# A small constant moved to the front of SBUF and padded to 128 bytes, in a kernel of linear attention and two MoE layers

**Profile.** How to read it: one execution, slowest core, us unless ns; L and a number is a source line. 1 busy time by engine, 2 the same in 40 slices (tenths; PEclk the granted TensorE clock), 3 DMA queues, 4 the chain that set the end, 5 groups by cost and what they waited for, 6 DMA issues and landing times.

```text
span 1062.1 us, 25784 instructions
## 1 busy us (share of the span) xinstructions
PE 1022.5 (96%) x11576; PEld 872.4 (82%) x11576; DVE 453.4 (43%) x761; ACT 349.5 (33%) x603; POOL 125.2 (12%) x129
## 2 busy tenths in 40 slices
PE   5699899999999999999999999999999999999998
PEld 5688888787878777899999988888888888888886
DVE  6495867575747573434434423223222222232221
ACT  1445153434342433433435432212212221221222
POOL 2272620202010200200001530000000000000000
PEclk9979899999999999999999999999999999999999
DMA  6631211111112000000002300000000000000000
GB/s 216 244 121 47 83 55 74 61 69 67 63 33 97 23 17 22 31 1 1 2 1 89 130 5 1 4 27 1 30 1 1 30 0 1 30 1 1 30 1 30
DMA packets 15756, 46.21 MB, mean 44 GB/s; under 512 B 2720, under 2 KB 3616, under 8 KB 15648
## 3 DMA queue, kind: packets, MB, share of 16 engines
q1 hardware_dynamic: 15648, 44.58, 11.7%
HBM read 38.67 MB, written 4.72 MB: 41 GB/s over the span
## 4 chain that ended last, share of the span: by engine, by line
PE 92%; DVE 4%; issue 2%; ACT 1%; DMA 0%; ACTq 0%; DVEq 0%
PE h_ps L432 47%; PE acc_ps L447 33%; PE att_ps L355 5%; DVE rkwd L515 2%; PE att_ps L403 2%; PE att_ps L391 1%; PE att_ps L367 1%; PE att_ps L380 1%; PE att_ps L341 1%; DVE A L489 1%; DVE A L501 1%; DMA rkwd<-rkw_in 0%; ACT G L685 0%; DVE G L556 0%; DVE act L548 0%
## 5 line engine op out<-in xcount | busy, mean ns | idle before, releaser
L432 PE MATMUL h_ps<-XS,W_rest 128*128 128x512 f32 x1080 | 258.3, 392 | 0.0
L432 PEld LDWEIGHTS h_ps<-XS,W_rest 128*128 128x128 f32 x1080 | 202.8, 188 | 45.8
L432 PE MATMUL h_ps<-XS,W 128*128 128x384 f32 (+1 forms) x1008 | 231.2, 375 | 5.4 <-issue 4.9
L447 PE MATMUL acc_ps<-G,W 128*128 128x384 f32 (+1 forms) x1008 | 222.5, 365 | 0.0
L556 DVE TENSOR_TENSOR G<-act,G 128x512 fp32r<-128x512 f32 (+1 forms) x184 | 125.3, 681 | 193.2 <-ACT G L685 193.2
L432 PEld LDWEIGHTS h_ps<-XS,W 128*128 128x128 f32 x1008 | 183.8, 193 | 24.7 <-issue 5.7
L447 PEld LDWEIGHTS acc_ps<-G,W 128*128 128x128 f32 x1008 | 183.8, 190 | 19.8
L685 ACT ACTIVATE G<-act 128x512 fp32r<-128x512 f32 (+1 forms) x184 | 109.4, 595 | 195.4 <-PE acc_ps L447 108.6
L551 DVE TENSOR_TENSOR act<-act,h_ps 128x512 f32<-128x512 f32 x72 | 49.5, 688 | 288.7 <-ACT act L674 288.7
L674 ACT ACTIVATE act<-h_ps 128x512 f32<-128x512 f32 x72 | 43.0, 597 | 284.6 <-PE h_ps L432 284.6
L447 PE MATMUL acc_ps<-G,W_rest 128*128 128x512 f32 x540 | 134.1, 393 | 0.8 <-DVE G L556 0.8
(11 more groups left out here) (40 smaller groups left out, 472.8 us busy)
## 6 DMA issues: line engine op xcount, KB each, us to landing
rkwd<-rkw_in SPq DMA_DIRECT2D x16, 768.0 KB, 6.2
rkwd<-rkw_in SPq DMA_DIRECT2D x16, 384.0 KB, 6.8
rkwd<-v_in SPq DMA_DIRECT2D x16, 384.0 KB, 5.9
W_raw<-w_in SPq DMA_DIRECT2D x16, 384.0 KB, 6.1
W_rest_raw<-w_in SPq DMA_DIRECT2D x10, 576.0 KB, 3.6
out<-X SPq DMA_DIRECT2D x18, 256.0 KB, 2.2
X<-Y SPq DMA_DIRECT2D x48, 24.0 KB, 1.9
W_first_raw<-w_in SPq DMA_DIRECT2D x2, 576.0 KB, 4.2
```

Source lines behind the costliest of these rows:

```text
L432: last = nc.tensor.matmul(h_ps[i][:, 0:w], weights(second, f, wp, half * DM + k * P), XS[x_buffer(t)][:, xp, k, 0:w], start=(p == 0 and k ...
L447: last = nc.tensor.matmul(acc_ps[:, k, 0:w], weights(second, f, wp, at + k * P), G[buffer(n)][:, gp, 0:w], start=(f == 0 and p == 0), stop ...
```

**Old kernel.**

| what | before |
|---|---|
| median of three runs | 1067.81 us |
| the profiled execution, its own time | 1063.87 us |
| its span in the profile | 1062.1 us |
| TensorE matmul (PE) busy | 1022.5 us, 96% |
| TensorE weight load (PEld) busy | 872.4 us, 82% |
| VectorE (DVE), ScalarE (ACT), GpSimd (POOL) busy | 453.4, 349.5, 125.2 us |
| chain that ended last: PE, DVE, issue | 92%, 4%, 2% |

**Computes.**

```python
# r, k, v, w: [4, 8, 768, 48]; u: [8, 48]; the MoE layers see 3072 tokens of 384
for t in range(S):
    cur = einsum('bhd,bhe->bhde', u[None] * kt, vt)
    y[:, :, t] = einsum('bhd,bhde->bhe', rt, state + cur)
    state = wt[:, :, :, None] * state + einsum('bhd,bhe->bhde', kt, vt)
x = y.transpose(0, 2, 1, 3).reshape(B * S, H * D)
h = x @ w_in                        # 384 -> 2048
x = (h * clip(h + 3, 0, 6) / 6) @ w_out
out = ((x @ w_a) * (x @ w_b)) @ w_out2     # 384 -> 1536 -> 384
```

**Patch.** The constant `three` (the bias of the first layer's clip) was one float for each partition, allocated behind `X`, `XS0`, `act0` and `G0`, and ahead of all other tensors. It is now allocated first, with 32 floats for each partition. The four tensors that stood ahead of it move up by 128 bytes. All tensors behind it are now preceded by sizes that are multiples of 128 bytes. No instruction is added, removed or reordered; the memset now writes 32 columns, and `hidden_read` still uses column 0.

```diff
+        three = alloc(top, "three", [P, 32])
         X = alloc(top, "X", [P, KT, TOK])
         XS0 = alloc(top, "XS0", [P, 2, KT, TB], f32r)
         act0 = alloc(top, "act0", [P, TB])
         G0 = alloc(top, "G0", [P, 2, TB], f32r)
-        three = alloc(top, "three", [P, 1])
 
 
         with ExitStack() as raw:
             W1_raw = alloc(raw, "W1_raw", [P, NF1, 2, WS1])
```

**Estimate beforehand.** TensorE was taken to bound the MoE tiles. Second-layer savings of 4.3 and 2.2 us (6.5 us) and 4 us in the first layer were taken as 10 us off 1067.8 us: 1058 us, range 1054 to 1074.5 us.

**Outcome.** The kernel now needs 1.1% less time.

The changed kernel takes 1053.64 us (median of five runs, 1053.03 to 1054.37), against 1065.94 us for the kernel before in its own five runs (1063.86 to 1068.16). The ratio is 0.9886, with a 95% interval of 0.9868 to 0.9904, so it is faster by 12.3 us. The profiled execution took 1053.03 us with a span of 1051.1 us; that of before took 1063.87 us with a span of 1062.1 us. So the two traces differ by 11.0 us, and they can be compared stretch by stretch.

What follows compares the result with a forecast made beforehand.

Steps and rivals of the forecast that it cites:

- TensorE bounds the MoE tiles, so only the time of a matmul counts: Second layer: TensorE is busy for the whole stretch at the full clock, so only each matmul's time counts.
- A moving operand that stands off from the weights' alignment is slower by 6.7 ns, and all become as fast as XS1: MoE matmuls: out of XS0 233.3 ns, out of XS1 226.7 ns; XS0 and G0 become as fast as XS1 and G1.
- The prediction's rival: 128-byte-aligned moving operands are slow as such; XS1 and G1 slow too, near 1074 us; slower by over 0.2%: 0.29.
- The other rival: XS1 and G1 are fast by their place far back in SBUF; nothing changes, 1068 us; within 0.2%: 0.21.
- After the change all agree: MoE operands: after the change, moving operands and weights agree in where they begin; no size of its own.
- The second layer loses 6.5 us (4.3 in three blocks, 2.2 in half of the projections): Second layer: three blocks of 12 tiles lose 0.12 us each, half of 72 projections 0.06 us each; 6.5 us.
- The first layer loses 4 us, out of 5.8 us for 48 tiles of 512 columns: First layer: some 48 tiles using XS0 and G0 lose up to 0.12 us each, 5.8 us; counted as 4 us.
- 1067.8 less 10 is 1058 us, at least 1054 us: Whole kernel: about 10 us off 1067.8 us gives 1058 us; the range's lower end is 1054 us.
- the cut in the first layer: First layer: up to 5.8 us counted as 4 us, an estimate, TensorE being busy 97.9 of 100 us among attention steps.

**Why the prediction was right in its direction and wrong in its size.**

The main cause of the measured outcome: in the kernel before, the moving operands `XS0` and `G0` began 32 bytes off the weights, modulo 256 bytes, and each 512-column matmul that read them took 233.3 ns (4.20 us for 18) where the same matmul out of `XS1` or `G1`, 0 bytes off, took 226.7 ns (4.08 us for 18). The change brought that distance to 0, and the 512-column groups of the second layer run at 4.08 and 2.04 us, but for a few beside a change of block (4.09 and 4.12 us). The kernel went from 1065.94 to 1053.64 us, ratio 0.9886 (0.9868 to 0.9904). What shows that it is the distance: with the constant only moved to the front, which leaves every MoE operand 32 bytes past a multiple of 128 but brings the distance to 0, the ratio was 0.9883; with the constant only padded to 128 bytes in its old place, which puts everything on multiples of 128 but leaves a distance of 128, it was 1.0006. Nor is it the place of a buffer: `XS1` began at the same byte, 188672, in the changed kernel, where its groups took 4.08 us, and in a kernel where it was moved alone by 96 bytes, where they took 4.20 to 4.21 us and the whole kernel 1073.85 us.

Point by point:

- *TensorE bounds the MoE tiles, so only the time of a matmul counts.* Right. It was busy for 100 of 100 us in both kernels, with 436 and 443 matmuls in the same 100 us at the full 2.4 GHz (a granted clock of 1.00).
- *A moving operand that stands off from the weights' alignment is slower by 6.7 ns, and all become as fast as XS1.* Right. The prediction's rival, that a moving operand on a multiple of 128 is slow as such, would have given 1074 us, and it is refuted by the changed kernel itself: `XS0` begins at a multiple of 128 in it, and is fast. The other rival, that `XS1` is fast by its place, fell when `XS1` and `G1` alone were moved by 96 bytes: its blocks went from 4.08 to 4.20 us and the kernel to 1.0080 of before.
- *After the change all agree.* This step led to the right end by the wrong reason. The prediction didn't say over how many bytes they have to agree; the change is described as putting everything on multiples of 128. By that reading the padding alone would have brought the gain, and it brought none. The agreement has to hold modulo 256 bytes: distances of 32, 64, 96 and 128 bytes were slow, a distance of 256 bytes was fast (0.9907). The move alone gives a distance of 0, because nothing odd-sized is left between the buffers and the weights; the padding that came with it did nothing (0.9886 with it, 0.9883 without). So the right end was in part luck: a change that did only what the reading asked for, multiples of 128 everywhere, would have gained nothing.
- *The second layer loses 6.5 us (4.3 in three blocks, 2.2 in half of the projections).* Right: 6.55 us between its first and its last hidden group.
- *The first layer loses 4 us, out of 5.8 us for 48 tiles of 512 columns.* Near in the sum, 4.36 us between the two traces, but made up otherwise. The traces are level (0.07 us apart) when the 512-wide tiles begin. The 39 of them that follow among the attention steps gain 2.63 us, 0.07 us each and not 0.12, and the last eight 0.74 us; that makes 3.37 us. The 384-wide tiles after them, which the prediction counted at nothing without a reason, gain the other 0.92 us. One pair of traces can't size the part among the attention steps well: the first 384-wide group behind them began at 450.16, 450.86 and 451.20 us in the three kernels with all distances 0, and between 452.31 and 457.31 us in the other five.
- *1067.8 less 10 is 1058 us, at least 1054 us.* This is the step that failed: the starting point, and the lower bound that hung on it. The start was the median of three runs, 1067.81 us. With two further runs it was 1065.94 us, 1.9 us less, and later sets of 21 and 15 further runs of the same kernel had medians of 1064.62 and 1064.55 us, over 3 us less. The gain was sized nearly right: the sum counted 10 us, the profiled executions differ by 10.8 us, and the 12.3 us between the medians has an interval of about 10 to 14 us. From 1064.6 us, 10 us less is 1054.6 us, within 1 us of the measured 1053.64 us. The prediction doesn't say how it came to 1054 us; that is 13.8 us under its start, room for the whole sum of 12.3 us without the cut in the first layer, and 1.5 us more. The start alone was off by more than that: single runs of the kernel before lay between 1061.86 and 1070.36 us. The changed kernel came out 0.4 us below the bound.

The Trainium skill (SBUF — State Buffer, section "Who interferes with whom") gives TensorE two SBUF read ports, one for the moving operand and one for weight loads, independent of each other, and says that TensorE never waits on anyone. By that rule the distance between the two operands could not matter, and the kernel would have stayed at 1066 us; the measurement decides against it for the time from one matmul to the next. The records of the weight loads themselves don't speak against the page, as they are 188 ns long in both kernels.

Busy time and mean ns of one weight load, second layer, 605 to 1030 us, before:

```profile
L432 PEld LDWEIGHTS h_ps<-XS,W_rest 128*128 128x128 f32 x1010 | 189.6, 188 | 43.0
```

The same of the changed kernel:

```profile
L432 PEld LDWEIGHTS h_ps<-XS,W_rest 128*128 128x128 f32 x1044 | 196.0, 188 | 40.6
```

So the 6.7 ns are not seen as a longer weight load, only as a longer time from one matmul to the next. Through what part of the chip the two addresses meet isn't shown by any run here.

**What to carry to other kernels.**

When TensorE is full and the same group of matmuls takes two different times, sort the groups by the buffers that they read before looking at anything else: here 4.20 against 4.08 us named the cause in the trace of the old kernel. Then compare the addresses of moving operand and weights modulo 256 bytes, not each address with a round number: an odd-sized constant between the two is enough to spoil it, and one ahead of both costs nothing. A forecast of 1% needs a starting time that is known better than 1%; where runs of a kernel scatter by 4 us on either side, the range has to hold that too. To compare such kernels, take a stretch in which TensorE never waits: the second layer took 434.15 us in all three kernels with distance 0, whose whole times lay between 1050.64 and 1057.80 us.

**What the runs showed of the hardware that was not expected.**

- The time between two 512-column float32r matmuls, each with its own weight load, is 226.7 ns when moving operand and weights begin at the same place modulo 256 bytes, and 233.3 ns at distances of 32 or 64 bytes. At 96 and 128 bytes groups of 18 took 4.18 to 4.22 us, so within 2 ns a matmul of that. All are at a granted clock of 1.00. The distances of 32 and 96 bytes were slow both with the moving operand ahead of the weights and with it behind them.
- For 384 columns the effect is small, and not there at every distance. Of the 864 matmuls in that stretch of the kernel before, 360 read `XS0` or `G0`, so its 0.92 us is an estimated 2.6 ns for each of them. With all weights on multiples of 128 and all moving operands 32 bytes past one, so that both pairs were off (by 96 and 32 bytes), the stretch took 152.43 us, no more than the 152.44 us of the changed kernel; with `XS0` and `G0` 128 bytes off it took 153.50 us, and with them 32 and `XS1` and `G1` 96 bytes off 154.15 us. Why a shorter matmul is largely spared is open.
- The effect doesn't follow the place in SBUF: moves of 32 to 96 bytes took it from the front buffers and gave it to the back ones. In the three kernels with weights at byte 71840 (before, constant in front without padding, `XS1` and `G1` moved), `XS0` was slow, fast and slow, and `XS1` fast, fast and slow.
- Not tried: distances below 32 bytes, 64 bytes with the moving operand behind the weights, other widths, other types, and a distance that differs between a matmul's own weights and those loaded during it.
